# Merged value loads, alternated score runs, and small steps moved between VectorE, ScalarE and GpSimd, in an attention and two-MLP kernel

## The chip, the cores and the metric

The kernel runs on one core of a Trainium2 chip. The metric is the device time of one execution in microseconds (us). A core has five engines that run their own instruction streams and meet through semaphores: TensorE (matrix products into the accumulation memory PSUM), VectorE, ScalarE, GpSimd, and SyncE, which here does nothing but issue DMAs. In the profile's rows they are PE (with PEld for its weight loads), DVE, ACT, POOL and SP. A semaphore wait stands in an engine's stream, so everything behind it on that engine waits too.

## The reference

Three layers in fp32, chained. Attention over 2 batches of 8 heads, 768 positions, head size 64, where a row sees the first `n_sink` (4) positions and the last `window` (128):

```python
scores = scale * np.matmul(q, k.transpose(0, 1, 3, 2))
keep = is_sink | in_window
scores = np.where(keep, scores, -1000000000.0)
scores = scores - np.max(scores, axis=-1, keepdims=True)
a = np.exp(scores)
a = a / (np.sum(a, axis=-1, keepdims=True) + 1e-09)
return np.matmul(a, v)
```

Then `x = relu(x @ w_in)**2 @ w_out` (512 to 2048 to 512), and a second MLP (512 to 1024 to 512) with a softmax-weighted activation, a layer norm and a gain in the middle. The output is 1536 x 512.

## The kernel before

Matrix products that need it are made of three fp32r products: an operand is split into a high and a low part (`x_hi`, `x_lo`, `act_hi`, `act_lo` and so on), the high part by a rounding copy, the low part by subtracting it. The program decides at run time between a banded form of the attention, for small windows, and a general one; here it takes the banded form (`banded_attention` on every engine).

**Tiling.** The 16 heads are worked in 8 pairs p, two heads u side by side (head 0 in rows 0 to 63 of TensorE's array, head 1 in rows 64 to 127). The 768 query rows are 6 blocks i of 128. Blocks 0 and 1 see 128 and 256 keys; blocks 2 to 5 see, for each half h of 64 rows, 208 keys: a band and 16 sink columns. The blocks form pieces (`PIECES = [[0, 1], [2], [3], [4], [5]]`) for score banks, and groups (`GROUPS = [[0], [1, 2], [3, 4]]`, in pieces) for the macro steps m = 0, 1, 2 of a pair.

**Scores** (L1434 to L1473). For each block, `score_group` runs over the halves h, then the key runs of this half, then the heads u; each is a 64x64 matmul whose place in the array is set by the head (rows) and the half (columns). `key_runs` gives one run of 208 keys for the blocks 2 and 4, and three runs for the blocks 3 and 5: the previous block's keys, the 16 sink columns, the own block's keys (128, 16, 64 wide for h = 0 and 64, 16, 128 for h = 1). An fp32 matmul shows as two MATMUL records.

**One block's way.** TensorE makes the scores; VectorE adds the mask and takes the row's negative maximum in one instruction (`mask_group`, L1004); ScalarE takes the exponential and adds up the row (`exp_block`, L647); VectorE adds 1e-9 to the row sums (L1015) and inverts them (L1017, both in `invert`, once per group for two blocks and two heads, 4 columns); GpSimd scales the probabilities (`scale_block`, L585); TensorE transposes them (`turn_units`, L1468); ScalarE and VectorE each copy one half of the result out of PSUM (`copy_turned`, L656 and L1023); TensorE multiplies with the values (`weigh`, L1515) into a bank pair whose two pieces (512 and 256 columns) are x of this pair; ScalarE makes `x_hi` (L661) and VectorE `x_lo` (L1028) of each piece.

**Order.** Each engine's order is written out by hand. TensorE runs, for each pair and m: the transposes of (p, m), the weighing of the step before, and the scores of the group four macro steps ahead. VectorE runs the masks of (p+1, m), one inversion, its copy for (p, m), and at m = 0 the two `x_low` of the pair before. ScalarE runs its copy for (p, m), two exponentials, and `x_high` of the second piece of the pair before at m = 0 and of the first piece of this pair at m = 2. Pair 0 has an order of its own: on VectorE masks of groups 0 and 1, inversion 0, masks of group 2, inversion 1. GpSimd waits for an inversion and scales the group's two blocks. After pair 5, ScalarE and VectorE also split the first two weight blocks of the first MLP (L693, L1110).

**Loads.** All DMAs go through SyncE's stream, in this order: the first pair's q and k in four pieces (L457 to L460), q and k of pair 1 (`load_qk`), the values of pairs 0 and 1 (`load_v`), a small gain, then q and k of pair 2 after pair 0's scores, and so on. `load_v` of a pair makes ten DMAs: two of `v_sb` (L443, 192 KB each) and, for each head, four of `v_mix`: sinks (L448), the two halves of the values of neighbouring blocks (L449, L450, 64 KB each), sinks again (L451). `v_mix` holds values in the order that the transposed probabilities of the blocks 2 to 5 need; GpSimd zeroes it once.

From about 84 us on, the two MLPs run; no line of theirs changes.

## Time and profile before

| what | before |
| --- | --- |
| median of 3 runs | 474.31 us (473.28 to 474.96) |
| profiled execution, its span | 471.6 us, 469.8 us |
| TensorE busy | 456.6 us (97%) |
| VectorE busy | 325.8 us (69%) |
| ScalarE busy | 293.2 us (62%) |
| GpSimd busy | 86.4 us (18%) |
| SyncE's queue | 20176 packets, 36.39 MB |

Times in rows are microseconds from the start of the span. The profiled execution is one run by itself, a little below the median of the timed runs. Busy time is a union of instructions, and matmuls overlap each other, so a busy TensorE says that something is in its array and not that it is full. The chain of waits is the list to read for what sets the end: it goes back from the last instruction, step by step, to what released each.

### The profile page before, as it was taken

Reading aid. Unit: us, or ns where it says so; the run is one execution under the profiler, and the core shown is the slowest. Engines: PE = TensorE matmul, PEld = TensorE weight load, DVE = VectorE, ACT = ScalarE, POOL = GpSimd, SP = SyncE. Lnnn points to the kernel's source line nnn. Section 1 sums busy time; section 2 is a strip of 40 time slices with the busy share of each in tenths; the row PEclk is TensorE's granted clock in tenths of the full one; section 3 lists DMA queues with packets and bytes.
Section 4 is the critical chain, followed back from the end, with each engine's and each line's share of the span. In section 5 each row is a group of like instructions: output and inputs, shape, how many; then the busy total and the mean of one; then the engine's idle time right before and its main releaser. Section 6 shows DMA issues by size and latency. Waiting matters only on the chain.

```text
span 469.8 us, 8577 instructions
## 1 busy us (share of the span) xinstructions
PE 456.6 (97%) x3250; PEld 373.8 (80%) x3250; DVE 325.8 (69%) x790; ACT 293.2 (62%) x624; POOL 86.4 (18%) x95
## 2 busy tenths in 40 slices
PE   6899989999999999999999999999999999999997
PEld 4688767888888878888888888888887888888885
DVE  6798875546687667665866558997669595857471
ACT  3899986556675556766667578764374746545441
POOL 4756554013441000000000200134203030000000
PEclk9999999999999999999999999999999999999999
DMA  6557566563001101011010162330000101000011
GB/s 218 182 160 256 174 231 201 191 227 122 1 0 45 45 0 46 23 46 45 23 46 22 46 221 70 114 90 23 0 0 1 45 1 45 24 23 24 23 46 45
DMA packets 20218, 36.94 MB, mean 79 GB/s; under 512 B 4944, under 2 KB 9296, under 8 KB 20048
## 3 DMA queue, kind: packets, MB, share of 16 engines
q1 hardware_dynamic: 20176, 36.39, 23.7%
q8 instruction: 25, 0.41, 0.4%
q14 instruction: 17, 0.14, 0.1%
HBM read 33.23 MB, written 3.15 MB: 77 GB/s over the span
## 4 chain that ended last, share of the span: by engine, by line
PE 88%; SPq 3%; DVE 3%; ACT 3%; issue 1%; DMA 1%
PE ps L1591 28%; PE ps L1641 16%; PE ps L1667 13%; PE ps L1615 10%; PE ps L1573 9%; PE ps L1450 4%; PE ps L1515 4%; PE ps L1468 3%; PE ps L1650 2%; DMA k_sb<-in_k_t 1%; ACT probs L647 1%; SPq L450 1%; DVE expo L1362 1%; SPq L451 1%; DVE y_lo_even L1154 0%
## 5 line engine op out<-in xcount | busy, mean ns | idle before, releaser
L1591 PE MATMUL ps<-act_hi,w_out_hi 128*128 128x512 f32 x192 | 74.7, 389 | 0.0
L1591 PE MATMUL ps<-act_hi,w_out_lo 128*128 128x512 f32 x192 | 74.7, 389 | 0.0
L1591 PE MATMUL ps<-act_lo,w_out_hi 128*128 128x512 f32 x192 | 74.7, 389 | 0.0
L647 ACT ACTIVATE probs<-probs,neg_max 128x208 f32<-128x208 f32 (+2 forms) x96 | 43.2, 454 | 7.4 <-DVE neg_max L1004 7.4
L585 POOL TENSOR_TENSOR probs<-probs,row_inv 128x416 f32<-128x416 f32 (+2 forms) x48 | 40.5, 865 | 29.1 <-DVE row_inv L1017 29.1
L793 ACT ACTIVATE e_snaps_home<-e_snaps_home 128x512 f32<-128x512 f32 x32 | 20.1, 628 | 35.4 <-DVE e_snaps_home L1235 35.4
L1591 PEld LDWEIGHTS ps<-act_hi,w_out_hi 128*128 128x128 f32 x192 | 36.0, 188 | 7.5
L1591 PEld LDWEIGHTS ps<-act_lo,w_out_hi 128*128 128x128 f32 x192 | 36.0, 188 | 7.5
L1591 PEld LDWEIGHTS ps<-act_hi,w_out_lo 128*128 128x128 f32 x192 | 36.0, 188 | 7.5
L1667 PE MATMUL ps<-w_out_hi,ln_hi 128*128 128x512 f32 x96 | 38.3, 399 | 0.1
L1667 PE MATMUL ps<-w_out_hi,ln_lo_sb 128*128 128x512 f32 x96 | 37.5, 391 | 0.0
L1667 PE MATMUL ps<-w_out_lo,ln_hi 128*128 128x512 f32 x96 | 37.4, 389 | 0.0
L1450 PE MATMUL ps<-k_sb,q_sb 64*64 64x128 f32 (+4 forms) x640 | 31.1, 302 | 5.5 <-DMA k_sb<-in_k_t 2.5
L1450 PEld LDWEIGHTS ps<-k_sb,q_sb 64*64 64x64 f32 x640 | 21.2, 145 | 11.7 <-DVE neg_max L1004 4.2
L898 ACT ACTIVATE expo<-neg_h,ff_negmax 128x1024 f32<-128x1024 f32 x12 | 13.8, 1153 | 24.0 <-DVE ff_negmax L1347 24.0
L1340 DVE CUSTOM_DVE_ANT_0 neg_h<-ps,snaps 128x512 f32<-128x512 f32 x18 | 12.2, 684 | 21.1 <-PE ps L1615 21.1
L1119 DVE CAST act_hi<-act_sq 128x512 fp32r<-128x512 f32 x16 | 6.8, 428 | 28.2 <-ACT act_sq L707 25.3
L613 POOL TENSOR_TENSOR w_out_lo<-w_out_raw,w_out_hi 128x512 fp32r<-128x512 f32 x8 | 17.3, 2158 | 47.4 <-ACT w_out_hi L750 47.4
L1573 PE MATMUL ps<-x_hi,w_in_hi 128*128 128x512 f32 x64 | 25.2, 394 | 0.0
L1573 PE MATMUL ps<-x_lo,w_in_hi 128*128 128x512 f32 x64 | 24.9, 390 | 0.0
L1573 PE MATMUL ps<-x_hi,w_in_lo 128*128 128x512 f32 x64 | 24.9, 389 | 0.0
L702 ACT ACTIVATE ps<-ps 128x512 f32<-128x512 f32 x16 | 9.3, 582 | 23.4 <-PE ps L1573 23.4
(190 smaller groups left out, 1153.5 us busy)
## 6 DMA issues: line engine op xcount, KB each, us to landing
w_out_ring<-in_w_out SPq DMA_DIRECT2D x32, 256.0 KB, 2.7
w_in_raw<-in_w_in SPq DMA_DIRECT2D x12, 512.0 KB, 3.7
w_out_raw<-in_w_out SPq DMA_DIRECT2D x8, 512.0 KB, 4.6
v_sb<-in_v SPq DMA_DIRECT2D x16, 192.0 KB, 2.9
out<-out_sb SPq DMA_DIRECT2D x12, 256.0 KB, 2.0
k_sb<-in_k_t SPq DMA_DIRECT2D x7, 408.0 KB, 5.8
q_sb<-in_q_t SPq DMA_DIRECT2D x7, 384.0 KB, 3.9
v_mix<-in_v SPq DMA_DIRECT2D x32, 64.0 KB, 2.6
```

The lines of the kernel that those rows point to most:

```text
L585: pool.tensor_tensor(rows, rows, inv, ALU.mult).then_inc(probs_ready, 1)
L613: pool.tensor_tensor(w2_out_lo[:, f, :], w2_out_raw[:, f, :], w2_out_hi[:, f, :], ALU.subtract).then_inc(w2_ready, 1)
L647: last = nc.scalar.activation(probs[:, b, u, cols], probs[:, b, u, cols], ACT.Exp, scale=-1.0, bias=neg_max[:, b, u, i:i + 1], accum_out=r ...
L793: nc.scalar.activation(part, part, ACT.Relu).then_inc(e_relu_done, 1)
L1450: last = mm(ps[HQ * h:HQ * (h + 1), score_bank(g, u), start:start + size], q_sb[rows, b, i * P + HQ * h:i * P + HQ * (h + 1)], keys[:, key ...
L1468: return nc.tensor.transpose(ps[:, PT_BANK + h, HQ * c:HQ * (c + 1)], columns[half, :], identity[half, half])
L1515: last = mm(ps[HEAD_DIM * u:HEAD_DIM * (u + 1), X_BANK + col // XW, col % XW:col % XW + size], values(u), moving, start=(m != 1 and n == 0 ...
L1573: last = mm(ps[:, H_BANK + u, :], w[:, u, c, :], x[:, c, t * TILE1:(t + 1) * TILE1], start=(c == 0 and m == 0), stop=(c == DC - 1 and m == 2))
L1591: last = mm(ps[:, Y_BANK[t] + c, :], w[slot][:, c * P:(c + 1) * P], a[slot], start=(first and m == 0), stop=(final and m == 2), skip_group ...
L1615: last = mm(ps[:, PROD_BANK[n], :], y[:, c, :], w[:, c, :], start=(FRESH[n] and c == 0 and m == 0), stop=(c == 1 and m == 2), skip_group_c ...
L1641: last = mm(ps[:, E_BANK[q % 2][n], :], w[:, c, :], x[:, c, :], start=(FRESH[n] and c == 0 and m == 0), stop=(c == 1 and m == 2), skip_gro ...
L1667: last = mm(ps[:, O_BANK + u, :], a, w[:, f, :], start=(f == 0 and m == 0), stop=(f == FC2 - 1 and m == 2))
```

## The change

- `load_v` loads both heads of a pair with one DMA where the pieces are large: one of `v_sb`, one each for the two `v_mix` halves, and four small ones for the sinks, 7 in all. `v_mix` changes its layout for it (half, then head).
- In `score_group` the key runs of the two halves are taken in turn; the runs of h = 1 come in reversed order, so that runs of equal width meet.
- GpSimd adds 1e-9 to the row sums, ahead of its wait for the inversion; VectorE's `invert` only waits for it and inverts.
- `x_high` of the second piece moves from ScalarE to VectorE, ahead of `x_low` of the same piece.
- For pair 0, VectorE's order becomes: pieces 0 and 1, inversion 0, pieces 2 and 3, inversion 1, piece 4.

```diff
-    V_LOADS = 2 + 2 * 4
+    V_LOADS = 1 + 2 + 2 * 2
             def load_v(p):
                 b = p % 2
-                for u in range(2):
-                    sp.dma_start(v_sb[:, b, u, :, :], v[2 * p + u, :, 0:QB, :]).then_inc(v_in[b], 16)
+                both = v[2 * p:2 * p + 2, :, :, :].rearrange("a p c d -> p a c d")
+                sp.dma_start(v_sb[:, b, :, :, :], both[:, :, 0:QB, :]).then_inc(v_in[b], 16)
                 if p < 2:
                     sp.wait_ge(mix_zero, 1)
+                sp.dma_start(v_mix[HQ:P, b, 0, :, :, :], both[0:HQ, :, 2:QB, :]).then_inc(v_in[b], 16)
+                sp.dma_start(v_mix[0:HQ, b, 1, :, :, :], both[HQ:P, :, 1:QB - 1, :]).then_inc(v_in[b], 16)
                 for u in range(2):
                     sinks = v[2 * p + u, 0:SINK_ROWS, QB, :].rearrange("(i s) d -> s i d", i=LATE)
-                    sp.dma_start(v_mix[P - TAIL:HQ, b, u, 0, :, :], sinks).then_inc(v_in[b], 16)
-                    sp.dma_start(v_mix[HQ:P, b, u, 0, :, :], v[2 * p + u, 0:HQ, 2:QB, :]).then_inc(v_in[b], 16)
-                    sp.dma_start(v_mix[0:HQ, b, u, 1, :, :], v[2 * p + u, HQ:P, 1:QB - 1, :]).then_inc(v_in[b], 16)
-                    sp.dma_start(v_mix[HQ:TAIL, b, u, 1, :, :], sinks).then_inc(v_in[b], 16)
+                    sp.dma_start(v_mix[P - TAIL:HQ, b, 0, u, :, :], sinks).then_inc(v_in[b], 16)
+                    sp.dma_start(v_mix[HQ:TAIL, b, 1, u, :, :], sinks).then_inc(v_in[b], 16)
...
                 for p in range(PAIRS):
                     for k in range(NG):
+                        blocks = slice(2 * k, 2 * k + 2)
+                        pool.wait_ge(exp_done, NG * p + k + 1)
+                        pool.tensor_scalar(row_den[:, p % 2, :, blocks], row_sum[:, p % 2, :, blocks], SUM_EPS, None, ALU.add).then_inc(den_done, 1)
                         pool.wait_ge(inv_done, NG * p + k + 1)
...
(ScalarE)
-                        if m == 0 and p > 0:
-                            x_high(p - 1, 1)
...
                 chunk(0, 0, 0, 2)
-                x_high(LAST, 1)
...
(VectorE)
             def invert(p, k):
                 b = p % 2
-                dve.wait_ge(exp_done, NG * p + k + 1)
                 blocks = slice(2 * k, 2 * k + 2)
-                dve.tensor_scalar(row_den[:, b, :, blocks], row_sum[:, b, :, blocks], SUM_EPS, None, ALU.add).then_inc(den_done, 1)
                 dve.wait_ge(den_done, NG * p + k + 1)
                 dve.reciprocal(row_inv[:, b, :, blocks], row_den[:, b, :, blocks]).then_inc(inv_done, 1)
+            def x_high(p, half):
+                dve.wait_ge(pv_done, 2 * p + half + 1)
+                dve.tensor_copy(x_rows(p, x_hi, half), ps[:, X_BANK + half, 0:X_WIDTH[half]]).then_inc(x_hi_done[half], 1)
...
             def banded_attention():
-                mask_group(0, 0)
-                mask_group(0, 1)
+                mask_piece(0, 0)
+                mask_piece(0, 1)
                 invert(0, 0)
-                mask_group(0, 2)
+                mask_piece(0, 2)
+                mask_piece(0, 3)
                 invert(0, 1)
+                mask_piece(0, 4)
...
                         if m == 0 and p > 0:
+                            x_high(p - 1, 1)
                             x_low(p - 1, 1)
...
                 chunk(0, 0, 0, 2)
+                x_high(LAST, 1)
                 x_low(LAST, 1)
...
(TensorE)
-                        for h in range(2):
-                            for at, key, size in key_runs(i, h):
+                        for runs in zip(key_runs(i, 0), key_runs(i, 1)):
+                            for h, (at, key, size) in enumerate(runs):
...
-                return [(0, pair + HQ * h, prev), (prev, pair + 2 * P, SINK_CAP), (prev + SINK_CAP, pair + P, ROW_BAND - SINK_CAP - prev)]
+                runs = [(0, pair + HQ * h, prev), (prev, pair + 2 * P, SINK_CAP), (prev + SINK_CAP, pair + P, ROW_BAND - SINK_CAP - prev)]
+                return runs if h == 0 else runs[::-1]
```

`mask_piece` is the body of `mask_group`'s loop, now a function of its own.

## Rows read from the trace of the kernel before

**Rows 1.** Chain of waits, attention stage: start, length, engine and line

```profile
17.86 4.07 DMA k_sb<-in_k_t
...
21.97 0.88 PE ps L1450 x16
...
30.05 0.81 PE ps L1450 x16
...
36.37 0.64 PE ps L1468 x15
37.01 1.07 PE ps L1515 x28
38.08 0.81 PE ps L1450 x16
...
61.86 0.60 ACT pt_sb L656
...
69.13 0.71 PE ps L1468 x16
...
76.40 0.71 PE ps L1468 x16
```

**Rows 2.** Timeline of the start: start, length, instruction, idle time before it

```profile
11.76 1.61 POOL L585 TENSOR_TENSOR probs<-probs,row_inv 128x256 f32<-128x256 f32 x2 [3.68 <-DVE row_inv L1017]
...
13.03 0.38 DVE L1004 CUSTOM_DVE_ANT_0 probs<-ps,mask_late 128x208 f32<-128x208 f32 x1 [0.86 <-PE ps L1450]
...
14.08 1.72 POOL L585 TENSOR_TENSOR probs<-probs,row_inv 128x416 f32<-128x416 f32 x2 [0.71 <-DVE row_inv L1017]
...
15.10 0.73 DVE L1015 TENSOR_SCALAR row_den<-row_sum 128x4 f32<-128x4 f32 x1
...
18.00 0.66 DVE L1023 COPY pt_sb<-ps 128x512 f32<-128x512 f32 x1
...
18.04 1.30 PE L1450 MATMUL ps<-k_sb,q_sb 64*64 64x208 f32 x32
...
20.41 0.64 PE L1515 MATMUL ps<-pt_sb,v_mix 128*64 128x64 f32 x16
```

**Rows 3.** Stretches: length, busy PE, PEld, DVE, ACT, POOL, clock, DMA, GB/s

```profile
24.00:36.00 12.00, 12.00 (x290) 9.76 (x287) 10.84 (x54) 11.22 (x44) 7.44 (x10) 1.00 0.55 172
```

**Rows 4.** Timeline of TensorE: an even block's first pass, an odd block, transposes

```profile
32.38 0.41 PE L1450 MATMUL ps<-k_sb,q_sb 64*64 64x208 f32 x4
...
32.79 0.90 PE L1450 MATMUL ps<-k_sb,q_sb 64*64 64x128 f32 x24
...
33.62 0.72 PE L1468 MATMUL ps<-identity,probs 64*128 64x64 f32 x16
```

**Rows 5.** Timeline of ScalarE in the steady part

```profile
32.95 0.37 ACT L661 ACTIVATE x_hi<-ps 128x256 fp32r<-128x256 f32 x1
```

**Rows 6.** Timeline of VectorE in the steady part

```profile
32.65 0.16 DVE L1015 TENSOR_SCALAR row_den<-row_sum 128x4 f32<-128x4 f32 x1
32.84 0.18 DVE L1017 RECIPROCAL row_inv<-row_den 128x4 f32<-128x4 f32 x1
32.94 0.53 DVE L1023 COPY pt_sb<-ps 128x384 f32<-128x384 f32 x1
33.38 0.42 DVE L1028 TENSOR_TENSOR x_lo<-ps,x_hi 128x256 fp32r<-128x256 f32 x1
...
35.18 0.66 DVE L1023 COPY pt_sb<-ps 128x512 f32<-128x512 f32 x1
```

**Rows 7.** Line L564: GpSimd's smallest operations, duration in ns min/median/max

```profile
L564 POOL TENSOR_SCALAR mask_late<-keep_sinks x2: 201/227/253, 6.5 to 7.5; 64x16 f32<-64x16 f32 x2
```

**Rows 8.** Lines of value loads on SyncE: time to issue one, ns min/median/max

```profile
L443 SPq DMA_DIRECT2D v_sb<-in_v x16: 327/432/470, 4.0 to 67.4; - x16
...
L449 SPq DMA_DIRECT2D v_mix<-in_v x16: 471/472/554, 5.7 to 70.6; - x16
...
L450 SPq DMA_DIRECT2D v_mix<-in_v x16: 583/597/1429, 6.2 to 71.1; - x16
```

More of the change, by code:

```diff
@@ L330, in build @@
     pv_done = sem("pv_done")
-    x_hi_done = sem("x_hi_done")
+    x_hi_done = [sem("x_hi_first_done"), sem("x_hi_second_done")]
     x_lo_done = sem("x_lo_done")
@@ L559, in _ @@
             pool.wait_ge(pool_const, 4)
-            pool.memset(v_mix[:, :, :, :, :, :].rearrange("p b u e i d -> p (b u e i d)"), 0.0).then_inc(mix_zero, 1)
+            pool.memset(v_mix[:, :, :, :, :, :].rearrange("p b e u i d -> p (b e u i d)"), 0.0).then_inc(mix_zero, 1)
             def band_mask(mask, kept):
@@ L660, in x_high @@
                 act.wait_ge(pv_done, 2 * p + half + 1)
-                nc.scalar.activation(x_rows(p, x_hi, half), ps[:, X_BANK + half, 0:X_WIDTH[half]], ACT.Copy).then_inc(x_hi_done, 1)
+                nc.scalar.activation(x_rows(p, x_hi, half), ps[:, X_BANK + half, 0:X_WIDTH[half]], ACT.Copy).then_inc(x_hi_done[half], 1)
             def banded_attention():
@@ L990, in mask_group @@
             def mask_group(p, k):
-                b = p % 2
                 for n in GROUPS[k]:
-                    g = NP * p + n
-                    dve.wait_ge(scores_done, g + 1)
-                    for i in PIECES[n]:
-                        if p == 0 and i < 2:
-                            dve.wait_ge(masks_ready, i + 1)
-                        if p == 0 and i == 2:
-                            dve.wait_ge(band_masks, 6)
-                        start = BAND_AT[i] - BAND_AT[PIECES[n][0]]
-                        mask = [mask_first, mask_second, mask_late][min(i, 2)]
-                        for u in range(2):
-                            last = dve.tensor_tensor_reduce(
-                                out=probs[:, b, u, BAND_AT[i]:BAND_AT[i] + BAND_WIDTH[i]],
-                                in0=ps[:, score_bank(g, u), start:start + BAND_WIDTH[i]], in1=mask[:, :],
-                                scale=-SCALE, scalar=-LOWEST, op0=ALU.add, op1=ALU.min, accum_out=neg_max[:, b, u, i:i + 1])
-                        last.then_inc(masked, 1)
+                    mask_piece(p, n)
@@ new lines, in mask_piece @@
+            def mask_piece(p, n):
+                b, g = p % 2, NP * p + n
+                dve.wait_ge(scores_done, g + 1)
+                for i in PIECES[n]:
+                    if p == 0 and i < 2:
+                        dve.wait_ge(masks_ready, i + 1)
+                    if p == 0 and i == 2:
+                        dve.wait_ge(band_masks, 6)
+                    start = BAND_AT[i] - BAND_AT[PIECES[n][0]]
+                    mask = [mask_first, mask_second, mask_late][min(i, 2)]
+                    for u in range(2):
+                        last = dve.tensor_tensor_reduce(
+                            out=probs[:, b, u, BAND_AT[i]:BAND_AT[i] + BAND_WIDTH[i]],
+                            in0=ps[:, score_bank(g, u), start:start + BAND_WIDTH[i]], in1=mask[:, :],
+                            scale=-SCALE, scalar=-LOWEST, op0=ALU.add, op1=ALU.min, accum_out=neg_max[:, b, u, i:i + 1])
+                    last.then_inc(masked, 1)
@@ L1023, in copy_turned @@
                 dve.tensor_copy(dst, src).then_inc(pt_high, 1)
+            def x_high(p, half):
+                dve.wait_ge(pv_done, 2 * p + half + 1)
+                dve.tensor_copy(x_rows(p, x_hi, half), ps[:, X_BANK + half, 0:X_WIDTH[half]]).then_inc(x_hi_done[half], 1)
             def x_low(p, half):
-                dve.wait_ge(x_hi_done, 2 * p + half + 1)
+                dve.wait_ge(x_hi_done[half], p + 1)
                 dve.tensor_tensor(x_rows(p, x_lo, half), ps[:, X_BANK + half, 0:X_WIDTH[half]], x_rows(p, x_hi, half),
@@ L1502, in weigh @@
                 own = lambda j: lambda u: v_sb[:, b, u, j, :]
-                mix = lambda e, i: lambda u: v_mix[:, b, u, e, i - 2, :]
+                mix = lambda e, i: lambda u: v_mix[:, b, e, u, i - 2, :]
                 i = 2 * m
```

## The prediction

> **What bounds the kernel now.** I read the chain of waits first, then the stretch table, then the timelines of each engine inside the attention stage. After 84 us the change touches nothing that the chain runs through: TensorE works without a break there, so what the attention stage gains or loses arrives unchanged at the end. All terms therefore come from the first 84 us.
>
> The chain shows three regimes [rows 1]. Up to 21.97 us it is SyncE's row of DMA issues and then the landing of the third pair's keys (4.07 us); TensorE had finished the last weighing ahead of it at 20.41 + 0.64 = 21.05 [rows 2], so it stood 0.9 us for these keys. From 21.97 to 61.86 TensorE alone is the chain, with a period of 38.08 - 30.05 = 8.03 us per pair of heads. From 61.86 ScalarE's exponentials, the first weight split and VectorE's masks take turns with TensorE. In the middle regime the others have little to spare: of 12.00 us TensorE is busy 12.00, ScalarE 11.22, VectorE 10.84, GpSimd 7.44 [rows 3]. So whatever TensorE saves soon meets ScalarE or VectorE.
>
> **The change part by part.**
>
> *Alternated score runs.* Blocks 3 and 5 have three key runs per row half. An even block (one run, four 64x64 tiles side by side) takes 32.79 - 32.38 = 0.41 us from its first matmul to the next block's; the odd block that follows takes 33.62 - 32.79 = 0.83 to the transposes' start [rows 4]. Both stream 208 columns per tile, but the odd one starts the second half only when the first is nearly through. Alternated, all four tiles should run together. The new form isn't in the trace: its bounds are 0.41 (as even) and 0.83 (no gain). A loss I exclude, since the same 24 matmuls run and each tile's own runs keep their order and sizes. The last run's tail ahead of the transposes stays, and the 16-column runs gain little from company, so I estimate 0.55, nearer to the even block: 0.28 saved, twice per pair. TensorE alone would come to 8.03 - 0.56 = 7.47 us.
>
> The Trainium skill speaks against this: "TensorE: Matmul & The Clock Gate", Part 3, says that a weight load overlaps running matmuls only where its row group differs. The two halves share their rows, so by that rule alternating would put loads behind matmuls and save nothing. The four tiles of the even block, two on the same rows, span 0.41 us together [rows 4], which speaks for the overlap; I give the rule the chance of the second rival.
>
> *x_high of the second piece from ScalarE to VectorE.* ScalarE loses an activation of 256 columns, 0.37 us [rows 5]. VectorE gains a copy of 256 columns from PSUM. Bounds: 0.30 (under the 256-column subtraction, 0.42) and 0.53 (the 384-column copy) [rows 6]. The 384- and 512-column copies differ by 0.13, so 0.40, and 0.03 until the subtraction that waits for it: 0.43. Behind it on VectorE stand x_low and the masks of the next two blocks.
>
> *Row sums on GpSimd.* VectorE loses three row_den per pair, 0.19 each (32.65 to the reciprocal's start at 32.84) [rows 6]. GpSimd gains three adds of 4 columns. The nearest row is its 16-column operation, 0.20 to 0.25 [rows 7]; above it I bound it by one scaling, 0.86 (half of 1.72) [rows 2]. I take 0.25. The add waits for the exponentials ahead of the scaling in GpSimd's queue, and VectorE's reciprocal, with the masks, copies and x splits queued behind it, now waits for GpSimd. The loop of one group is add 0.25, reciprocal 0.18, scaling 1.72 and two hand-overs, 0.16 together by my estimate: 2.3 us, against a third of the period, 2.5. So it is covered; VectorE would wait some 0.2 us in one group of three, ahead of idle time.
>
> *The sum of the middle.* VectorE's path from a pair's first scores (30.05 + 0.81 = 30.86) to the end of the copy at 35.18 + 0.66 was 4.98 us [rows 1, 6]. It loses two row_den (0.38) and gains 0.43: 5.03. With 0.06 (estimate) until TensorE sees it, then TensorE's transposes 0.64, weighing 1.07 and next scores 0.81 [rows 1], the loop closes in 7.6. That is 0.13 above TensorE's own 7.47: in the old trace this copy ended 0.5 ahead of the transposes at 36.37, and now it is late. So the period goes to 7.6, a gain of 0.43 per pair, over the five pairs between 21.97 and 61.86: **2.2 us**. The bounds are 0 (odd blocks unchanged) and 2.8 (no tie with VectorE).
>
> *Merged loads.* Per pair SyncE issues 7 DMAs for 10; those gone cost 0.43, 0.47 and 0.60 [rows 8], with gaps 1.6 us. If a merged DMA cost as much as its two parts, nothing is gained; I take one part's price, since these issues cost about the same for 64 KB as for 192. Two pairs stand ahead of the third pair's q and k: 3.2 us sooner, so the keys issued at 17.86 go at 14.6 and land near 18.7. In the middle SyncE's order (q and k behind the values) only gets looser.
>
> *The start.* With the keys out of the way TensorE would start the third pair at 21.05; the rest comes from pair 0, followed row by row [rows 2]. VectorE starts block 5's mask at 13.03, after 0.86 idle for scores. These come sooner; instead it waits for the second reciprocal, whose add stands behind GpSimd's first scaling. That starts some 0.95 sooner (10.8 for 11.76, for the first inversion now stands ahead of block 3's mask) and ends near 12.4; add and reciprocal bring the mask to 12.8: 0.2 sooner. The next pair's first masks are 0.5 sooner, as their scores follow a shorter block. Then row_den at 15.10, which took 0.73 because it ended only with GpSimd's scaling (14.08 + 1.72 = 15.80), is gone: the copy behind it is 0.8 sooner. At the copy of 18.00 the add must wait for the third scaling (to about 17.0), leaving 0.6, while the scores at 18.04 end 1.1 sooner through their odd block; with the transposes waiting for that copy, the third pair's scores start near 19.8 to 19.9 instead of 21.97, after the keys' landing at 18.7. **2.1 us**, bounds 0 (loads no sooner) and 2.6.
>
> *The late part.* From 61.86 ScalarE's stretch and the weight split are untouched; up to 69.13 one row_den goes (0.2), and of the odd blocks before 76.40 about 0.1 stays, since VectorE's masks stand behind the new copy [rows 1]. **0.3 us**, bounds -0.3 and 0.6. The last x_high and x_low run under TensorE's first-layer matmuls.
>
> Sum: 2.2 + 2.1 + 0.3 = 4.6 us. The profiled execution took 471.6 (span 469.8): 467.0 by this sum. It lies 2.7 below the median shown, 474.31; the same difference on the median gives **469.7 us**.
>
> **The rivals.** *GpSimd's loop becomes the bound (slower).* If the small add costs far more than 0.25, each group's loop, 2.06 plus the add, passes 8.03 / 3 = 2.68 from an add of 0.62. At the upper bound, 0.86, the period is 3 x 2.92 = 8.76: 0.73 more over five pairs, 3.7; the start keeps about 0.3 of its gain and the late part loses 0.5: 478.2. For it: the reciprocal's wait is new and everything on VectorE stands behind it. Against: GpSimd's 0.20 to 0.25 for 16 columns [rows 7]. It decides against the change from an add of about 0.7. Chance 0.06.
>
> *Alternating saves nothing.* The halves still run one after the other. TensorE's 8.03 stays; the start keeps 1.8 (its last odd block saves nothing), the late part 0.3: 474.3 - 2.1 = 472.2. For it: no row shows halves with three runs each beside each other. Against: the even block's tiles. Chance 0.12.
>
> *The loads come no sooner.* A merged DMA issues for as long as its parts, or its landing grows with its size, and the third pair waits until 21.9 again; the middle and late parts remain: 474.3 - 2.5 = 471.8. For it: the third pair's keys took 4.07 us to land as it was [rows 1], and some issues take 1.4 us [rows 8]. Chance 0.11. This and the one before together: 474.0, chance 0.05.
>
> **How the numbers follow.** The forecast has 0.66, with its own range from 468.2 to 471.2 (middle 1.5 to 2.8, start 1.4 to 2.6). A measurement of this kernel can tell about 0.3%, 1.4 us, from no change. Faster by more: all of the forecast, 0.07 of the second rival and 0.08 of the third, 0.81. Slower: the first rival and a trifle, 0.07. Within: 0.12. The range that leaves two in ten out goes from 468.0 to 472.6, taking in the two middle rivals at their centres.
>
> **What would show it.** Right: the odd block spans about 0.55 to the next kind of matmul; the third pair's scores start near 19.8 with no DMA ahead of them in the chain; the period of a pair near 7.6, with transposes waiting for VectorE's copy; GpSimd's add at 0.2 to 0.3, before the scaling, and reciprocals that wait under 0.3 us. Wrong: an odd block of 0.8, keys that land after 20.5, adds over 0.6 us, a period of 8.0, or a first-layer stage that no longer follows without a gap.

## The result, and the profile after

The changed kernel takes **468.74 us** (median of 7 runs, 468.17 to 471.74), the kernel before 473.28 beside it on the same chip (471.32 to 474.96): a ratio of 0.9906, 95% interval 0.9878 to 0.9935. A second set of the unaltered changed kernel gave 468.71 us and 0.9889 (0.9852 to 0.9927). It is about 1% faster, and the forecast of 469.7 us lies 1 us off. The profiled execution took 468.74, its span is 466.9. (One run of the kernel before among those below, 478.90 us, was in a slower state and is left out of ranges and ratios.)

Only the attention stage moved: the first layer's unbroken row of matmuls begins at 80.97 us instead of 83.87, which is the whole difference of the two profiled runs. The line of the kernel before:

```profile
83.87 5.69 PE ps L1573 x24
```

In the changed kernel, the chain's shares first (the page), then the chain itself (start, length, engine and line), for comparison with [rows 1]:

```profile
PE 91%; DVE 4%; ACT 3%; issue 2%; POOL 0%; POOLq 0%
```

```profile
20.80 0.81 PE ps L1460 x16
...
28.52 0.81 PE ps L1460 x16
...
36.24 0.81 PE ps L1460 x16
...
59.12 0.60 ACT pt_sb L659
...
65.01 0.68 PE ps L1460 x23
...
73.51 0.71 PE ps L1479 x16
...
80.97 5.71 PE ps L1584 x24
```

SyncE and DMA have left the chain: nothing waits for the third pair's keys any more. Its scores start at 20.80 in the chain (20.73 in the timeline below) instead of 21.97 (1.17 us), the middle up to ScalarE's row lasts 59.12 - 20.80 = 38.32 instead of 39.89 (1.57), the late part 21.85 instead of 22.01 (0.16): 2.90 together. The period of a pair is 7.72 (28.52 to 36.24), where it was 8.03.

TensorE's timeline (start, length, instruction, idle time before it) shows two things:

```profile
13.67 0.90 PE L1479 MATMUL ps<-identity,probs 64*128 64x64 f32 x12
14.50 1.82 PE L1460 MATMUL ps<-k_sb,q_sb 64*64 64x208 f32 x32
16.26 1.08 PE L1479 MATMUL ps<-identity,probs 64*128 64x64 f32 x16
...
20.73 0.88 PE L1460 MATMUL ps<-k_sb,q_sb 64*64 64x128 f32 x16
...
30.85 1.03 PE L1460 MATMUL ps<-k_sb,q_sb 64*64 64x208 f32 x32
31.25 0.63 PE L1460 MATMUL ps<-k_sb,q_sb 64*64 64x128 f32 x24
31.83 0.71 PE L1479 MATMUL ps<-identity,probs 64*128 64x64 f32 x16
...
33.28 1.15 PE L1460 MATMUL ps<-k_sb,q_sb 64*64 64x208 f32 x32
33.75 0.68 PE L1460 MATMUL ps<-k_sb,q_sb 64*64 64x128 f32 x24
34.46 0.71 PE L1479 MATMUL ps<-identity,probs 64*128 64x64 f32 x16
```

(The lines at 31.25 and 33.75 are the odd blocks out of the groups above them.) In the middle an even and an odd block now span 31.83 - 30.85 = 0.98 us up to the transposes, where it was 33.62 - 32.38 = 1.24 [rows 4]: the odd block fell from 0.83 to 31.83 - 31.25 = 0.58. In the start the same kinds of group are much slower: 1.82 us for the scores at 14.50 against 1.03 at 30.85, 1.08 for the transposes at 16.26 against 0.71. That is the slower of TensorE's two levels (1.2 GHz where 2.4 is full): 1.82 to 1.03 is a factor of 1.77, and so is 1.56 to 0.88, the scores at a granted clock of 0.50 and of 1.00 in the kernels with ten loads (below). It lasted until about 17.1 us, in the kernel before until about 13.5. There the trace's record of granted clocks begins, with the rise; ahead of it the views' clock column gives 1.00 whatever the level, and only durations tell.

Lines of the other parts: the 12 us stretch of [rows 3] (same columns), GpSimd's new add, VectorE's timeline, and the issue of the merged loads on SyncE (ns min/median/max).

```profile
24.00:36.00 12.00, 11.93 (x296) 9.52 (x292) 10.81 (x56) 11.52 (x43) 9.17 (x15) 1.00 0.66 196
```

```profile
L591 POOL TENSOR_SCALAR row_den<-row_sum x24: 221/221/225, 10.3 to 72.5; 128x4 f32<-128x4 f32 x24
```

```profile
31.65 0.41 DVE L1029 CAST x_hi<-ps 128x256 fp32r<-128x256 f32 x1
...
33.32 0.37 DVE L1007 CUSTOM_DVE_ANT_0 probs<-ps,mask_late 128x208 f32<-128x208 f32 x1
...
33.70 0.66 DVE L1024 COPY pt_sb<-ps 128x512 f32<-128x512 f32 x1
...
35.82 0.18 DVE L1018 RECIPROCAL row_inv<-row_den 128x4 f32<-128x4 f32 x1 [0.29 <-POOL row_den L591]
```

```profile
L443 SPq DMA_DIRECT2D v_sb<-in_v x8: 378/379/434, 4.0 to 62.7; - x8
...
L446 SPq DMA_DIRECT2D v_mix<-in_v x8: 607/621/1268, 4.5 to 63.2; - x8
...
L447 SPq DMA_DIRECT2D v_mix<-in_v x8: 602/610/1265, 5.3 to 64.5; - x8
```

The add takes 0.22 us, VectorE's copy of the x piece 0.41, and a merged load issues for about the price of one part (0.38, 0.62 and 0.61 where L443, L449 and L450 took 0.43, 0.47 and 0.60 [rows 8]). TensorE and VectorE tie in the second pair of blocks, which takes 34.46 - 33.28 = 1.18 us instead of 0.98. The transposes start 0.10 behind VectorE's copy (33.70 + 0.66 = 34.36): the tie that the prediction expected. A second one it did not have. The odd block's scores wait for VectorE's mask of the block whose PSUM bank they reuse (`masked` in `score_group`); that mask ends at 33.32 + 0.37 = 33.69, and the odd block starts at 33.75, 0.47 behind its even block instead of 0.40 (30.85 to 31.25).

### The profile page after: what moved, and what is told of

It is laid out like the page before. It is cut to its first block, busy times and chain, and to the rows that moved or that the text cites. A ratio compares the mean times of both kernels' runs of the same rounds, so it can differ in the third digit from the quotient of the medians.

```text
span 466.9 us, 8553 instructions
## 1 busy us (share of the span) xinstructions
PE 454.6 (97%) x3250; PEld 371.7 (80%) x3250; DVE 324.8 (70%) x774; ACT 291.1 (62%) x616; POOL 91.7 (20%) x119
## 4 chain that ended last, share of the span: by engine, by line
PE 91%; DVE 4%; ACT 3%; issue 2%; POOL 0%; POOLq 0%
PE ps L1602 28%; PE ps L1652 16%; PE ps L1678 13%; PE ps L1626 10%; PE ps L1584 9%; PE ps L1460 5%; PE ps L1526 4%; PE ps L1479 3%; PE ps L1661 2%; ACT probs L650 1%; DVE expo L1372 1%; DVE y_lo_even L1164 0%; DVE probs L1007 0%; DVE keep_a L962 0%; DVE neg_h L1350 0%
## 5 line engine op out<-in xcount | busy, mean ns | idle before, releaser
L585 POOL TENSOR_TENSOR probs<-probs,row_inv 128x416 f32<-128x416 f32 (+2 forms) x48 | 40.5, 865 | 13.5 <-DVE row_inv L1018 13.5
L1460 PE MATMUL ps<-k_sb,q_sb 64*64 64x128 f32 (+4 forms) x640 | 28.0, 309 | 4.5 <-DVE neg_max L1007 2.8
L1460 PEld LDWEIGHTS ps<-k_sb,q_sb 64*64 64x64 f32 x640 | 18.2, 149 | 11.7 <-DVE neg_max L1007 7.1
L632 POOL TENSOR_TENSOR y_sums<-y_raw 128x256 f32<-128x256 f32 x5 | 5.7, 1148 | 95.4 <-DVE act_lo L1231 40.3
```

Of the source, the lines that this page charges most:

```text
L585: pool.tensor_tensor(rows, rows, inv, ALU.mult).then_inc(probs_ready, 1)
L1460: last = mm(ps[HQ * h:HQ * (h + 1), score_bank(g, u), start:start + size], q_sb[rows, b, i * P + HQ * h:i * P + HQ * (h + 1)], keys[:, key ...
```

## The experiments

Twelve kernels ran, in three sets of four; those of a set ran on one chip, each in five rounds beside the kernel before. Ratios are to the kernel before.

| kernel | median us | ratio, 95% interval | third pair's scores at | first layer at |
|---|---|---|---|---|
| before (profile) | 473.3 to 474.5 | 1 | 21.97 | 83.87 |
| changed | 468.74 | 0.9906 (0.9878 to 0.9935) | 20.73 | 80.97 |
| changed, again | 468.71 | 0.9889 (0.9852 to 0.9927) | 20.57 | 81.35 |
| alternation alone | 475.78 | 1.0034 (1.0004 to 1.0064) | 23.66 | 88.65 |
| merged loads alone | 470.66 | 0.9951 (0.9928 to 0.9975) | 20.70 | 82.63 |
| all but alternation | 470.25 | 0.9908 (0.9872 to 0.9944) | 20.77 | 82.11 |
| all but merged loads | 475.49 | 1.0019 (0.9989 to 1.0050) | 23.29 | 88.32 |
| the same, wait filled | 474.21 | 1.0000 (0.9971 to 1.0029) | 23.27 | 84.45 |
| all but x_high on VectorE | 468.43 | 0.9881 (0.9839 to 0.9923) | 20.45 | 80.14 |
| all but sums on GpSimd | 470.07 | 0.9932 (0.9907 to 0.9956) | 19.72 | 82.94 |
| all but sooner inversion | 470.06 | 0.9923 (0.9893 to 0.9952) | 20.19 | 82.39 |
| changed, start filled | 469.36 | 0.9905 (0.9869 to 0.9941) | 19.70 | 79.32 |
| x_high on ScalarE, keys before weights | 468.11 | 0.9883 (0.9842 to 0.9924) | 20.77 | 80.14 |
| all together | 467.58 | 0.9884 (0.9851 to 0.9917) | 19.72 | 79.80 |

The last two columns are from each kernel's one profiled execution: the scores by the timeline, the first layer by the chain, which starts a group up to 0.07 us later. Only the second set has the unaltered changed kernel beside it; elsewhere "above" or "below the changed kernel" compares medians of different chips, and the ratios are the safer guide.

**Alternation alone.** The kernel before, with the changed kernel's loop over runs and its `key_runs`:

```diff
-                        for h in range(2):
-                            for at, key, size in key_runs(i, h):
+                        for runs in zip(key_runs(i, 0), key_runs(i, 1)):
+                            for h, (at, key, size) in enumerate(runs):
```

> The kernel before with one part of the change, the alternated runs of the odd blocks' scores. Theory (the order of the runs alone shortens the group at m = 0 by some 0.3 us, and the keys' arrival holds the start): third pair's scores still at about 21.9 us, period of a pair about 7.7, time some 1.6 us below before, ratio about 0.9965. First rival (TensorE was not the bound of the middle once it is a little faster, and the alternation pays only with the eased engines): period above 7.9, ratio above 0.999. Second rival (the order saves nothing and the middle's gain came from the eased ScalarE): the score group at m = 0 stays at 1.24 us.

The mechanism came as the theory had it, the time did not. The period is 7.70 (33.59 to 41.29), so the order alone gives the middle its whole gain. But TensorE stood 3.69 us at the third pair for keys that landed at 23.62, and then ran at half clock. Of that wait 0.92 was there before; 1.08 more is TensorE's own speed (through with the weighing at 19.97, before at 21.05); the other 1.69 is that the keys landed later than the 21.93 of the kernel before. They were issued at 18.30 instead of 17.86 and took 5.32 us instead of 4.07, and nothing in the edit touches that. A second wait of this kind, which the kernel before has with 1.61 us, stands before the eighth pair. TensorE's timeline, then a stretch (columns as [rows 3]):

```profile
23.66 1.13 PE L1450 MATMUL ps<-k_sb,q_sb 64*64 64x128 f32 x12 [3.69 <-DMA k_sb<-in_k_t]
...
69.35 0.88 PE L1450 MATMUL ps<-k_sb,q_sb 64*64 64x128 f32 x16 [3.05 <-DMA k_sb<-in_k_t]
```

```profile
23.00:28.00 5.00, 4.34 (x60) 3.35 (x64) 2.50 (x12) 1.25 (x5) 0.54 (x1) 0.50 0.16 66
```

A granted clock of 0.50 is the lower level. The third pair took 33.59 - 23.66 = 9.93 us, 2.2 more than the steady period. An edit that saves 0.3 us in each pair made the kernel slightly slower (the interval begins just above 1). That it did so by its own speed, through longer waits and the clock that falls in them, is argued: one trace does not tell what share the late landing has, or how often it comes.

**All but alternation.** The same edit undone in the changed kernel.

> The changed kernel with the old order of the odd blocks' runs. Theory: score group at m = 0 back at 1.24 us, period back at 8.0, some 1.6 us above the changed kernel (ratio to the kernel before about 0.994); the start keeps its 1.2 us. Rival (the middle's gain came from the freed ScalarE and the earlier sums): period stays at 7.7 to 7.8, and the time within 0.5 us of the changed kernel.

As the theory in the trace: the group takes 1.30 us again, the period is 8.02 (28.79 to 36.81), the start is kept (20.77), the first layer comes at 82.11.

```profile
31.19 1.30 PE L1460 MATMUL ps<-k_sb,q_sb 64*64 64x208 f32 x32
```

The freed ScalarE and the earlier sums give the middle nothing while TensorE needs 8.02 itself. In time the median lies 1.5 us above the changed kernel's, as expected, but the ratio came out at 0.9908 and not 0.994, which does not tell the two kernels apart.

**All but merged loads.** The changed kernel with ten loads for a pair:

```diff
-                sp.dma_start(v_sb[:, b, :, :, :], both[:, :, 0:QB, :]).then_inc(v_in[b], 16)
+                for u in range(2):
+                    sp.dma_start(v_sb[:, b, u, :, :], v[2 * p + u, :, 0:QB, :]).then_inc(v_in[b], 16)
...
-                sp.dma_start(v_mix[HQ:P, b, 0, :, :, :], both[0:HQ, :, 2:QB, :]).then_inc(v_in[b], 16)
-                sp.dma_start(v_mix[0:HQ, b, 1, :, :, :], both[HQ:P, :, 1:QB - 1, :]).then_inc(v_in[b], 16)
...
+                    sp.dma_start(v_mix[HQ:P, b, 0, u, :, :], v[2 * p + u, 0:HQ, 2:QB, :]).then_inc(v_in[b], 16)
+                    sp.dma_start(v_mix[0:HQ, b, 1, u, :, :], v[2 * p + u, HQ:P, 1:QB - 1, :]).then_inc(v_in[b], 16)
```

> The changed kernel with the ten unmerged value loads of a pair, in the changed kernel's layout of the mixed tile. Theory (the loads' issues on SP's queue held back pair 2's keys in the kernel before, and the merged ones are why they land at 19.3): keys land near 21.9 again, third pair's scores at about 21.9, some 1.1 us above the changed kernel, ratio to before about 0.993. Rival (the start is set by the engines' chain of the first two pairs, whose own speed the change raised): third pair's scores stay at 20.8 and the time is the changed kernel's.

The theory named the right wait and put it several times too small: some 6 us above the changed kernel (0.011 to 0.013 in the ratio), not 1.1. Without the merged loads the rest of the change wins nothing. TensorE's timeline and one stretch:

```profile
23.29 1.56 PE L1460 MATMUL ps<-k_sb,q_sb 64*64 64x128 f32 x16 [3.40 <-DMA k_sb<-in_k_t]
...
68.88 0.88 PE L1460 MATMUL ps<-k_sb,q_sb 64*64 64x128 f32 x16 [3.42 <-DMA k_sb<-in_k_t]
```

```profile
23.00:28.00 5.00, 4.71 (x64) 3.62 (x68) 2.71 (x12) 2.24 (x9) 1.12 (x2) 0.50 0.17 68
```

TensorE was through with the weighing at 19.89, just where the prediction put it, and then stood 3.40 us, since the keys were issued at 18.77 and landed at 23.24 (17.86 and 21.93 in the kernel before). Behind this wait the scores take 1.56 us instead of 0.88. Third pair's scores to the fourth's: 33.28 - 23.29 = 9.99. The eighth pair's keys, at 68.88, make TensorE wait once more, and again the clock falls (0.58 from 70 to 74 us). So the first layer's 88.32 against 80.97, 7.35 us, has three parts: 2.56 of later scores in the third pair, 2.26 of slow work behind them (by the next experiment), and some 2.5 behind that, with the eighth pair's wait.

**The same, with the wait filled.** Ten of the warm-up matmuls ahead of the third pair's wait, into a PSUM bank that is overwritten later:

```diff
+    FILL = {(2, 0): 10}
...
+                    for _ in range(FILL.get((p, n), 0)):
+                        mm(ps[:, X_BANK + 1, :], warm[:, 0:P], warm, start=True, stop=True)
```

> The kernel with ten unmerged value loads and otherwise all of the change (475.5 us), with ten of the warm-up matmuls put in TensorE's order ahead of the third pair's scores, where it stood still for 3.4 us waiting for the keys. Theory (that standstill made the granted clock fall to half from 23.3 to about 30 us, and this, not the late keys alone, is why it came out 6.7 us above the changed kernel): the 128-column score matmuls of pair 2 stay at 269 ns, the period of the third pair is 7.7 to 7.8 again (10.0 without the fill), and the time falls by about 2 us, to 473.5. Rival (the clock falls for another reason, such as the load on the chip, or the fill itself delays the scores): period of the third pair still near 10, time unchanged or above.

Its timeline and the same stretch:

```profile
19.69 2.56 PE L1450 MATMUL ps<-w_in_hi 128*128 128x512 f32 x10
23.27 0.88 PE L1464 MATMUL ps<-k_sb,q_sb 64*64 64x128 f32 x16 [1.03 <-DMA k_sb<-in_k_t]
```

```profile
23.00:28.00 5.00, 4.73 (x112) 3.81 (x112) 3.74 (x18) 2.83 (x11) 1.72 (x2) 1.00 0.36 119
```

The keys came no sooner (23.23), but the clock stayed at 1.00 and the third pair took 31.00 - 23.27 = 7.73. So in this place the standstill makes the clock fall, and the fall costs 9.99 - 7.73 = 2.26 us in the profile. (The two profiled runs differ by more, 4.35 us, but the eighth pair's wait differs too: 0.22 us here, 3.42 there.) In the medians the fill won 1.3 us, by ratios that overlap, where 2 was expected. The Trainium skill says as much in "TensorE: Matmul & The Clock Gate", Part 1, "HAM oscillation": a kernel whose TensorE waits for transfers between its matmuls drops to the lower level and pays again to come back. This pair of traces agrees.

**Merged loads alone.** The kernel before with the changed kernel's seven loads and its layout of the mixed tile, nothing else.

> The kernel before with the merged value loads alone (seven loads for a pair instead of ten, in the new layout of the mixed tile). Theory (the merged loads bring the third pair's keys to about 19.3 us and take away TensorE's standstill in the start, in which the granted clock falls in some runs; the middle's period is left at 8.03): third pair's scores at 21.1 to 21.6 us, profiled time about 0.7 below the kernel before's best, median 471.5 to 472.5, ratio 0.994 to 0.996. Rival (a third fewer loads also spares the value loads' queue in the middle, and the late pairs' keys come sooner): ratio 0.992 or below. Other side (the merged loads land in another order and their wide rows hold up the masks' or the first pair's data): third pair's scores at 22 us or later, ratio 0.999 or above.

Ratio within the expected one, median 0.8 below it; the middle is as before. The third pair's scores start at 20.70, 0.4 us sooner than expected and where the changed kernel has them (20.73): the merged loads alone have the whole gain of the start. They do so although TensorE is at its lower level there too:

```profile
13.92 0.90 PE L1468 MATMUL ps<-identity,probs 64*128 64x64 f32 x12
```

The times also draw together: 469.65 to 472.49 in 12 runs, against 470.54 to 476.86 of the kernel before (24 runs, same chip) and 472.68 to 476.82 of all but merged loads (12 runs, another chip). That the loads alone make the spread is not shown: sums on VectorE, below, with merged loads, runs from 469.35 to 472.92.

**All but x_high on VectorE.** The second x piece's high part back on ScalarE:

```diff
(ScalarE)
+                        if m == 0 and p > 0:
+                            x_high(p - 1, 1)
(VectorE)
                         if m == 0 and p > 0:
-                            x_high(p - 1, 1)
                             x_low(p - 1, 1)
```

> The changed kernel with the second x piece's high part back on ScalarE. Theory (in the middle VectorE's path ties with TensorE's, and the period came out 0.12 above the forecast 7.6 because VectorE carries 0.43 us more in a pair): the period falls to about 7.55, the time some 0.8 us below the changed kernel, ratio to before about 0.989. Rival (ScalarE's queue is what ties, so the move was needed): period 7.8 to 8.0, the time 0.5 to 1.5 us above the changed kernel. Third answer (neither ties): period 7.72 and the same time.

The theory's period, but not its time: 7.55 (28.01 to 35.56), and 0.3 us in the end. TensorE's timeline shows a new wait, for the sixth pair's keys; the stretch (columns as [rows 3]) and the chain show the other thing that came next, ScalarE without a break:

```profile
28.01 0.88 PE L1456 MATMUL ps<-k_sb,q_sb 64*64 64x128 f32 x16
...
35.56 0.88 PE L1456 MATMUL ps<-k_sb,q_sb 64*64 64x128 f32 x16
...
43.54 0.67 PE L1456 MATMUL ps<-k_sb,q_sb 64*64 64x128 f32 x12 [0.36 <-DMA k_sb<-in_k_t]
```

```profile
28.00:36.00 8.00, 8.00 (x204) 6.69 (x204) 7.03 (x33) 8.00 (x33) 6.19 (x10) 1.00 0.66 200
```

```profile
49.09 1.80 ACT probs L650 x8
...
59.05 0.90 ACT probs L650 x4
```

ScalarE is busy 8.00 of 8 us, and from 49 us the chain runs through its exponentials. The period is ScalarE's own length now; TensorE needs 7.48 where nothing holds it (5.08 from 47.28 to 52.36 us of the changed kernel's timeline, and 2.40 on to 54.76). So the engine that was relieved by the change is the one that ends last here.

**All but sums on GpSimd.** The addition back on VectorE:

```diff
(GpSimd)
-                        pool.wait_ge(exp_done, NG * p + k + 1)
-                        pool.tensor_scalar(row_den[:, p % 2, :, blocks], row_sum[:, p % 2, :, blocks], SUM_EPS, None, ALU.add).then_inc(den_done, 1)
(VectorE)
+                dve.wait_ge(exp_done, NG * p + k + 1)
+                dve.tensor_scalar(row_den[:, b, :, blocks], row_sum[:, b, :, blocks], SUM_EPS, None, ALU.add).then_inc(den_done, 1)
```

> The changed kernel with the addition to the row sums back on VectorE (three of 0.16 us in a pair). Theory (VectorE's path ties with TensorE's in the block after m = 0, and the sums are on it): period 7.85 to 7.95 instead of 7.72, the time 0.6 to 1.1 us above the changed kernel. Rival (VectorE's queue has room for 0.16 us where the sums stand): period 7.72 to 7.75, no change. On the other side (GpSimd's round trip costs more than the sums, as it would where the reciprocal waits for GpSimd): period 7.6, the time 0.5 us lower.

The theory, and more than it: the period is 8.13, with the transposes late in both odd groups:

```profile
27.85 0.88 PE L1459 MATMUL ps<-k_sb,q_sb 64*64 64x128 f32 x16
...
34.26 0.72 PE L1478 MATMUL ps<-identity,probs 64*128 64x64 f32 x16 [0.24 <-issue]
...
35.98 0.88 PE L1459 MATMUL ps<-k_sb,q_sb 64*64 64x128 f32 x16
```

That is 0.41 us of period, 8.13 for 7.72, for three sums of 0.16 on VectorE. (The trace puts this idle time down to "issue"; VectorE's copy ahead of it ended at 34.16, 0.1 before the transposes, as in the changed kernel.) With the runs alternated, four kernels now give the period against what VectorE carries: neither x_high nor the sums 7.55, the sums alone 7.70 (alternation alone), x_high alone 7.72 (changed), both 8.13. **VectorE sets the middle as soon as it carries anything more than in the first of these, and the two moves of the change cancel each other there.**

The start goes the other way: the third pair's scores come at 19.72, a full microsecond sooner than in the changed kernel, since TensorE is at full level before its first transposes, which took 0.90 at 13.67 there:

```profile
13.42 0.59 PE L1478 MATMUL ps<-identity,probs 64*128 64x64 f32 x12
```

The ratio of 0.9932 is not clear of the changed kernel's 0.9906. The median lies 1.3 us above it, where 0.6 to 1.1 was expected, and the traced run has a late fall of the clock besides (next experiment).

**All but sooner inversion.** Pair 0's masks and inversions in the old order (`mask_group(0, 0)`, `mask_group(0, 1)`, `invert(0, 0)`, `mask_group(0, 2)`, `invert(0, 1)`).

> The changed kernel with the old order of pair 0's masks and inversions on VectorE. Theory (the first scaling moves from 10.8 to about 11.6 us, but the first transposes stand behind the second pair's first scores on TensorE until 13.6 us, so that it is hidden): third pair's scores at 20.6 to 20.9 us, time within 0.3 us of the changed kernel. Rival (the later scalings reach the second and third transposes, and TensorE waits for them): third pair's scores 0.4 to 0.8 us later, time as much above.

Inconclusive. In the start the old order is not later but sooner (20.19; TensorE has the masks for the group at 10.90 that began at 11.33, and its full speed is back earlier), as neither answer had it. The median is 1.3 us above the changed kernel's, but in the trace that arises late, where the clock fell once more. A stretch of this kernel, then the same of the changed one:

```profile
66.00:72.00 6.00, 5.74 (x102) 4.55 (x104) 4.82 (x23) 3.73 (x15) 4.45 (x8) 0.72 0.74 233
```

```profile
66.00:72.00 6.00, 5.34 (x123) 4.37 (x125) 5.03 (x24) 5.07 (x20) 5.07 (x8) 1.00 0.69 218
```

The order of the first inversions is not needed for such a fall: sums on VectorE, with the new order, shows 0.72 in the same stretch, and all but merged loads 0.83. What brings it here stays open.

**Changed, unaltered and with the start filled.** Beside the unaltered kernel, the one with TensorE kept at work in the start:

```diff
-    WARM_UPS = 6
+    WARM_UPS = 10
+    FILL = {(0, 2): 1, (0, 4): 1}
```

> The changed kernel once more, unaltered, so that the kernels beside it are compared on one chip: 468.7 us, ratio to before about 0.990.

> The changed kernel with TensorE kept at work in the start: four more of the warm-up matmuls ahead of the attention (they fill 4.4 to 6.1 us, in which it stood still) and one in each of the gaps at 8.5 and 10.8 us, where it waits for the masks; all write a PSUM bank that is overwritten later. Theory (in the changed kernel TensorE's matmuls stay at the slow level until about 17.1 us, against 13.5 in the kernel before, because it worked in shorter pieces with gaps between them, and that ate 0.9 of the 2.1 us forecast for the start): the 128-column score matmuls reach 269 ns at 15 us or sooner, third pair's scores start at 19.8 to 20.0 us (20.7 before the edit), the time is 0.7 to 0.9 us below the changed kernel. Rival (the start is set by the chain of masks, exponentials and scalings, and the clock only hides in it): third pair's scores stay within 0.2 us of 20.7. Rival that it harms: the extra matmuls push the first scores or the second gap's group back by up to 0.4 us each and nothing comes back, third pair's scores at 21.0 or later.

TensorE's timeline of the filled one:

```profile
14.39 0.68 PE L1464 MATMUL ps<-k_sb,q_sb 64*64 64x128 f32 x24 [0.53 <-DVE neg_max L1008]
15.53 0.71 PE L1483 MATMUL ps<-identity,probs 64*128 64x64 f32 x16 [0.46 <-issue]
...
19.70 0.88 PE L1464 MATMUL ps<-k_sb,q_sb 64*64 64x128 f32 x16
```

The transposes at 15.53 take 0.71 us, not 1.08, and the third pair's scores start at 19.70, the place that the prediction gave them. So the theory on the start holds in the trace: profiled time 467.01, 2.1 below the unaltered kernel's profiled 469.12. The median does not follow: 469.36 against 468.71. In the six runs besides the profiled one the mean granted clock was 0.993 to 0.996; five of the unaltered kernel's six were at 0.999 or 1.000. It seems that the clock fell somewhere in most of them, but no trace shows where.

**Keys before weights.** x_high on ScalarE as before, and SyncE's early weight loads one step later:

```diff
                         load_qk(p + 1)
+                    if p - 1 in W1_AT:
+                        load_w1(W1_AT[p - 1])
                     sp.wait_ge(pv_done, 2 * (p - 1))
                     load_v(p)
-                    if p in W1_AT:
-                        load_w1(W1_AT[p])
```

> The changed kernel with the second x piece's high part on ScalarE, as in the run before, and the two early weight loads of SP moved behind the next pair's key load. Theory (with the shorter period the fifth and seventh pairs' keys, issued behind the weights, land at 43.50 and 59.74 us, just as TensorE comes to wait for them, which is why the period of 7.55 gave only 0.3 us in the end): keys of those pairs land over 1 us before they are wanted, the periods there fall to 7.55 to 7.9, the time is 0.6 to 1.0 us below the changed kernel, 467.8. Rival (what follows 59 us is set by the exponentials and the first weights' conversion on VectorE and ScalarE): the time within 0.3 us of the changed kernel. On the other side: the weights come later and their conversion with them, the first layer starts later, time 0.5 to 1 us above.

(The expectation numbers the pairs from zero.) The waits are gone. The eighth pair's first scores in the unaltered changed kernel of the same set, then here:

```profile
62.03 0.67 PE L1460 MATMUL ps<-k_sb,q_sb 64*64 64x128 f32 x12 [1.49 <-DMA k_sb<-in_k_t]
```

```profile
59.41 0.88 PE L1456 MATMUL ps<-k_sb,q_sb 64*64 64x128 f32 x16
```

But the first layer comes at 80.14, exactly as with x_high on ScalarE and the weights unmoved: the scores' 0.4 us (59.79 there) are lost again to ScalarE, whose exponentials and weight conversion end last, as the rival said. (The third pair's scores began 0.3 us later here, 20.77 for 20.45, before any of this.) The median is 0.6 below the unaltered kernel's, within the uncertainty.

**All together.** x_high on ScalarE, keys before weights, ten warm-ups and `FILL = {(0, 2): 2, (0, 4): 2, (1, 2): 1}`.

> The changed kernel with all that looked useful: the second x piece's high part on ScalarE, the weights' loads behind the keys, ten warm-up matmuls and five fills of TensorE's gaps in the start. Theory (the three gains add, since each takes away what held up the one before: the start, the period, the keys): third pair's scores at 19.7 us, period 7.55 throughout, first layer at 78.6 to 79.2 us (81.0 in the changed kernel), time 466.5 to 467.0, ratio to before about 0.985. Rival (the late stretch after 58 us, bound by ScalarE's exponentials and the first weights' conversion, does not move with TensorE): first layer at 79.8 or later, time within 0.5 us of 468.1. On the other side: TensorE comes to its waits sooner, stands still longer in them and the granted clock falls in some runs, as the median of the kernel with the fills alone suggests (469.4, with its profiled run at 467.0): median 468.5 to 470.

Start and period as expected (19.72, and 7.56 from 27.28 to 34.84), the first layer at 79.80, 0.6 later than expected (ScalarE's stretch again); 467.58 us, ratio 0.9884. That is not distinguishable from the changed kernel's 0.9889 and 0.9906, so no version is shown to beat it. Part of what is missing is a gap in TensorE's timeline for which the trace names nothing, 1.23 us here and 0.68 in the changed kernel's same place:

```profile
44.95 0.28 PE L1479 MATMUL ps<-identity,probs 64*128 64x64 f32 x2 [1.23 <-issue]
```

## Why the prediction was right, and where it was not

**The number.** The sum of 4.6 us was too large: the profiled runs differ by 2.9. What brought 469.7 near 468.74 is a second error. The kernel before was taken 2.7 us above its profiled run, and the same was added for the changed kernel, whose profiled run is its median. So two errors, 1.7 in the sum and 2.7 in the offset, nearly cancel; that the forecast lies only 1 us off is luck. The medians differ by 4.5 us, more than the profiled runs, since the profiled run of the kernel before lies low in a wide spread and the change draws the runs together, which the prediction did not have: the kernel before ran from 470.5 to 478.1 us over all sets, the changed one from 467.3 to 471.7.

The traced run of the kernel before is one of its good ones. Of its 68 runs beside the experiments, 21 had a mean granted clock of 0.999 or 1.000, as the traced run did, with a median of 472.2 us; the other 47 were lower, with 474.4. Of the changed kernel's 13 runs, ten were at 0.999 or 1.000, with a median of 468.7. And the traced run has the shortest landing of the third pair's keys in all fourteen traces, 4.07 us (elsewhere 4.4 to 6.1): they landed at 21.9, in the three traced experiments with ten loads at 23.2 to 23.6, with merged loads at 18.1 to 19.8. So it fits that late keys and the fall of the clock behind them (2.26 us) spread the kernel before, but that is argued: no trace of one of its slower runs was taken, and merged loads alone has a mean below 0.999 in nine of its twelve runs without being the slower for it (its trace has a granted clock of 1.00 from 4.7 to 8.0 us and of 0.50 from there to 14.9).

**The middle: 1.6 for 2.2.** The steps held one by one: the odd block 0.58 (forecast 0.55), the copy 0.41 (0.40), the add 0.22 (0.25), transposes that wait for VectorE's copy. The size of the tie was off: TensorE alone needs 7.48 (7.47 forecast), but VectorE's path closes in 7.72 (7.6), in part by a wait that the prediction did not have, that of the odd block's scores for VectorE's mask. The rival "alternating saves nothing" fell with 1.30 against 1.03 us for the group; the rule of the Trainium skill behind it ("TensorE: Matmul & The Clock Gate", Part 3: a weight load overlaps only where the row group differs) does not decide here, where the two halves share their rows and alternating them still saves 0.27.

**The start: 1.2 for 2.1, the step that failed.** The loads came as forecast (keys issued at 14.31, forecast 14.6, landed at 19.31, forecast 18.7), and so did VectorE's and GpSimd's rows. Missing was TensorE's level: the prediction took the durations of [rows 2] for the new start, but TensorE stayed at the lower level until 17.1 us, and the third pair's scores came at 20.73 and 20.57. With the full level sooner they come at 19.70 (start filled) and 19.72 (sums on VectorE), and with ten loads TensorE is free at 19.89: within the 19.8 to 19.9 forecast, or 0.1 ahead. Why the level stayed low is argued only. That shorter groups with gaps keep it there fits the filled start; but merged loads alone, with the old groups, has the slow transposes too. By the prediction the loads were to bring the third pair to 21.05 and the other parts to 19.8 to 19.9; merged loads alone reaches 20.70, and in the changed kernel's traces the other parts add nothing to speak of.

**The late part: 0.16 for 0.3**, and **GpSimd's loop** is no bound: reciprocals wait 0.29 us in one group of three, in front of idle time, as said. But the move's worth was priced only as a tie: without it the period is 8.13. It pays for x_high's move, no more, and in the start it goes with the later full level (20.73 against 19.72).

**Loads no sooner** was the rival to fear, and under-priced: it was given 471.8 us, while all but merged loads measured 475.49, above the kernel before's median. Priced was the landing alone. In the trace the keys came later still (23.24), the other parts had shortened the way to the wait, and the clock fell in it and once more at the eighth pair.

## What to carry to other kernels

When a change speeds up the engine in front of a wait for data, first move the data: else the saved time can turn into standstill, and where the clock fell in it here, that alone cost 2.26 us. Two moves of work between the same engines should be priced together on the engine that receives, for here one paid just for the other (7.72 us with both, 7.70 with neither). And a forecast made from one profiled run needs the spread of the runs beside it, since a change can act on the spread as much as on the profile.

## What the runs showed of the hardware

- Standing 3.4 to 3.7 us for a transfer, TensorE came back at a granted clock of 0.50, while a standstill of 0.92 us in the same place (the kernel before) left it at 1.00. Ten matmuls without use in the wait kept it at 1.00.
- In every trace some SyncE issues take 1.0 to 2.1 us instead of 0.4 to 0.6, at places that differ from kernel to kernel; the third pair's keys met it in the changed kernel (1.57 us at 14.31). No row says why.
- Three VectorE operations of 0.16 us on four columns cost 0.41 us of an 8 us period, nearly their full length, although VectorE was busy only 10.81 of 12 us in the changed kernel's stretch, without them.
